# Storing each result tile as two 64-partition halves, on SyncE's and ScalarE's DMA queues

## The diff under test

Each of the 16 stores becomes two. SyncE issues the one of partitions 0 to 63 after the same wait as before; ScalarE, after everything else in its program, waits for the same additions and issues the one of partitions 64 to 127. Each engine waits for its own 16 stores at the end, on a semaphore of its own. `HD` is 64 and `P` is 128.

```diff
+        out_act_done = sem("out_act_done")
@@ SyncE @@
                         sp.wait_ge(dve_evac, p.evac0 + n + 1)
-                        sp.dma_start(outT[m * P:(m + 1) * P, t0:t0 + HALF], x[:, m, t0:t0 + HALF]).then_inc(out_done, 16)
+                        sp.dma_start(outT[m * P:m * P + HD, t0:t0 + HALF], x[0:HD, m, t0:t0 + HALF]).then_inc(out_done, 16)
             sp.wait_ge(out_done, 16 * B * 2 * DT)
@@ ScalarE, at the end of its program @@
+            for p in phases:
+                if p.name == "out":
+                    for n in range(p.n_banks):
+                        m, t0 = n // 2, p.b * S + n % 2 * HALF
+                        act.wait_ge(dve_evac, p.evac0 + n + 1)
+                        act.dma_start(outT[m * P + HD:(m + 1) * P, t0:t0 + HALF],
+                                      x[HD:P, m, t0:t0 + HALF]).then_inc(out_act_done, 16)
+            act.wait_ge(out_act_done, 16 * B * 2 * DT)
```

## The computation

```python
# x: (2, 768, 512), gated: (2, 768, 512), w_out: (512, 512)
v_s = np.einsum('ts,bsd->btd', w_sg, v_n) + b_sg[None, :, None]
gated = u * v_s
return (x + gated @ w_out).astype(np.float32)
```

## The kernel as it stood

| | before |
|---|---|
| time, median of 3 runs | 355.75 us (355.08 to 356.0) |
| time of the profiled execution | 355.76 us |
| its span in the trace | 354.0 us |
| PE (TensorE matmul) busy | 347.0 us, 98% |
| DVE (VectorE) busy | 249.6 us, 70% |
| ACT (ScalarE) busy | 154.8 us, 44% |
| POOL (GpSimd) busy | 152.7 us, 43% |
| granted TensorE clock | 9 (90% or more of full speed) in all 40 slices |
| last step of the chain that ended last | 351.14 us, 0.56 us, DVE x L1166 |
| 16 stores outT<-x on SyncE's queue | 192.0 KB each, median 1.9 us from issue to landing |

### Profiler output for the unedited kernel

The page is one execution under the profiler, slowest core; times in us unless marked ns, Lnnn a source line. Parts: engine busy times, 40 slices in busy tenths (PEclk is TensorE's granted clock), DMA queues, the critical chain, the costliest instruction groups (busy, mean ns, idle before and its releaser), DMA issues.

```text
span 354.0 us, 6451 instructions
## 1 busy us (share of the span) xinstructions
PE 347.0 (98%) x2546; PEld 320.9 (91%) x2546; DVE 249.6 (70%) x351; ACT 154.8 (44%) x261; POOL 152.7 (43%) x111
## 2 busy tenths in 40 slices
PE   7999989999999999999999999999999999999996
PEld 5788878879999999999988888998899999999996
DVE  4868787876498887999658542891487499983604
ACT  1365745677522312463335342755329737232000
POOL 2225562425888860574058032498960047000000
PEclk9999999999999999999999999999999999999999
DMA  7984637600491300120165105043420000000404
GB/s 257 392 287 157 203 133 227 203 8 25 144 343 48 113 0 1 48 72 31 30 203 139 31 15 164 0 133 106 142 89 2 0 11 13 1 2 0 172 7 178
DMA packets 19757, 36.56 MB, mean 103 GB/s; under 512 B 2320, under 2 KB 7568, under 8 KB 19728
## 3 DMA queue, kind: packets, MB, share of 16 engines
q1 hardware_dynamic: 19584, 36.12, 31.0%
q10 hardware_dynamic: 144, 0.04, 0.1%
HBM read 33.00 MB, written 3.15 MB: 102 GB/s over the span
## 4 chain that ended last, share of the span: by engine, by line
PE 88%; DVE 5%; issue 3%; DMA 2%; ACT 1%; SPq 0%; DVEq 0%; ACTq 0%
PE bank L651 58%; PE ypair L651 18%; PE bank L619 5%; DVE am L978 2%; DMA stage<-in_w_theta 2%; PE bank L707 1%; PE ypair L593 1%; DVE x L968 1%; PE ypair L583 1%; PE bank L606 1%; PE bank L552 1%; DVE frac L1057 1%; ACT sin L775 1%; PE bank L568 1%; DVE st L988 1%
## 5 line engine op out<-in xcount | busy, mean ns | idle before, releaser
L651 PE MATMUL bank<-wtok,ring 128*128 128x384 f32 x216 | 39.3, 334 | 0.0
L651 PEld LDWEIGHTS bank<-wtok,ring 128*128 128x128 f32 x216 | 37.6, 188 | 0.2
L996 DVE TENSOR_TENSOR ring<-x,ring 128x512 fp32r<-128x512 f32 (+1 forms) x20 | 24.6, 1252 | 16.9 <-ACT ring L794 16.6
L651 PE MATMUL bank<-sgop,ring 128*128 128x384 f32 x198 | 35.8, 335 | 0.0
L651 PE MATMUL bank<-aop,ring 128*128 128x384 f32 x198 | 35.4, 334 | 0.0
L996 DVE TENSOR_TENSOR ring<-zr,ring 128x512 fp32r<-128x512 f32 x24 | 30.5, 1300 | 6.9 <-ACT ring L794 6.7
L651 PEld LDWEIGHTS bank<-sgop,ring 128*128 128x128 f32 x198 | 34.3, 188 | 0.5 <-DVE ring L996 0.4
L651 PEld LDWEIGHTS bank<-aop,ring 128*128 128x128 f32 x198 | 34.4, 188 | 0.0
L1213 POOL TENSOR_TENSOR sgop<-stage,sgop 128x768 fp32r<-128x768 f32 (+1 forms) x11 | 22.8, 2096 | 24.6 <-ACT sgop L827 24.6
L1201 POOL TENSOR_TENSOR zr<-xn,cos 128x512 f32<-128x512 f32 x12 | 16.0, 1336 | 33.8 <-ACT cos L784 33.8
L794 ACT ACTIVATE ring<-x 128x512 fp32r<-128x512 f32 (+1 forms) x20 | 14.0, 713 | 24.7 <-PE bank L651 24.7
(11 more groups left out here) (153 smaller groups left out, 841.3 us busy)
## 6 DMA issues: line engine op xcount, KB each, us to landing
stage<-in_w_sgT SPq DMA_DIRECT2D x9, 384.0 KB, 3.0
q_in<-in_qT SPq DMA_DIRECT2D x12, 256.0 KB, 3.4
kT_in<-in_kT SPq DMA_DIRECT2D x12, 256.0 KB, 4.0
k_in<-in_k SPq DMA_DIRECT2D x12, 256.0 KB, 4.0
v_in<-in_v SPq DMA_DIRECT2D x12, 256.0 KB, 3.1
outT<-x SPq DMA_DIRECT2D x16, 192.0 KB, 1.9
stage<-in_w_tok_rT SPq DMA_DIRECT2D x6, 384.0 KB, 6.2
stage<-in_w_sgT SPq DMA_DIRECT2D x12, 192.0 KB, 2.5
```

The lines of the kernel that those rows point to most:

```text
L651: mm = pe.matmul(banks[p.bank0 + n][:, 0:cols], still[a], move[w], start=(k == 0 and j == 0 and (p.name not in ("tok", "sg") or p.fresh)), ...
L996: dve.tensor_tensor(ring[:, r % RING, 1, 0:n], src, ring[:, r % RING, 0, 0:n], ALU.subtract).then_inc(split_lo, 1)
```

## On the chip

The kernel needs nearly the same time, 0.25% more.

The changed kernel takes 356.57 us (median of 17 runs, 356.07 to 357.89) against 355.90 us for the kernel before (17 runs, 355.08 to 356.33). The medians are 0.67 us apart. The ratio of the times is 1.0025 with a 95% interval of 1.0018 to 1.0032, which is about 0.9 us (0.64 to 1.14): slower, where no change was forecast. The time lies 0.27 us above the range, whose upper end was 356.3 us.

A forecast was written before the change was run, and what follows sets the result against it. TensorE was taken to set the pace until 351.1 us, leaving only a tail of about 1.9 us to change. Its terms summed to -0.17 to +0.1 us, about zero, giving 355.7 us (355.1 to 356.3, 8 times in 10).

The forecast's parts named there:

- the place: Tail after the last addition (351.14 to 351.70 us): only this, about 1.9 us or 0.5% of the time, can move the end.
- ScalarE's stores of the first batch: Behind ScalarE's last rounding: they pile up and leave in a burst, but land before the tail, under TensorE's work.
- the price of a half: Last store's issue and completion: halved issue starts data up to 0.17 us earlier; against it ScalarE's 0.08 us and two completions.
- the issue: Issue of the last store, 0.33 us: if halved for 64 partitions, data starts up to 0.17 us earlier.
- ScalarE's issue and the second completion: In the tail: ScalarE's issue takes 411 ns instead of 332, 0.08 us more; the later of two completions counts.
- two halves move side by side like one store: Last store's 0.6 us of data: one store fills the DMA engines at 350 to 400 GB/s, so halves gain nothing.
- what lies outside the trace: Time beyond the span, which ends at 354.0 us: the prediction gave it no term.
- The sum: All terms of the tail together: between -0.17 and +0.1 us, so about zero.
- the starting point: Time of the kernel before from which the forecast counted: 355.75 us.
- The rival that was named: Last half on ScalarE's queue lands after 3.0 us instead of 1.9, making 356.85 us; given little, slower by over 0.3%: 0.05.

## Looking back

### Why the prediction was wrong

The changed kernel took 356.57 us where 355.7 us (355.1 to 356.3) was forecast. The main cause is that the last store's two 64-partition halves took 0.57 us longer from the last addition to the end of the trace than the whole store had.

**What was right: the place.** The forecast said that only the stretch behind the last addition can move the end, since the earlier stores run under TensorE's matmuls. With 15 stores split and only the last one whole, the kernel took 356.05 us, a ratio of 1.0003 (0.9993 to 1.0013) to the kernel before. ScalarE's stores of the first batch did leave in a burst at its last rounding (335.9 to 341.1 us) and cost nothing that shows.

**What failed first: the price of a half.** The forecast took one thing that could shrink, the issue (0.33 us for 128 partitions, perhaps half for 64), and allowed at most 0.1 us of loss for ScalarE's issue and the second completion. The issue grew instead, to 0.47 us on SyncE and 0.50 on ScalarE, for half as many partitions. The data began 1.09 us after the issue instead of 0.82. This belongs to the main cause of the measured loss: **a store of 64 partitions is slower than one of 128 with twice the bytes, and two at once are slower still.** Either half alone, the other not stored at all, landed after 2.1 us, where the whole 192 KB landed after 1.9 us; with both, the later landed after 2.4 us. The stretch from the last addition to the end of the trace grew from 2.86 to 3.43 us, by 0.57 us, and halves of the same bytes and on the same two queues, but cut by tokens with all 128 partitions in each, brought it back to 2.91 us. The time of that kernel was 355.93 us (ratio 0.9993, 0.9978 to 1.0008), lower than its tail and the time outside its trace account for, so scatter helped it. Every cut here was at partition 64: whether the number of partitions counts or which ones they are, no run shows.

**What failed second: that two halves move side by side like one store.** The forecast said that the whole store already fills the DMA engines (350 to 400 GB/s for 0.6 us) and that two halves would gain nothing there. They lost: 0.9 us for the same bytes. Issued at the same moment, ScalarE's half began to move about 0.45 us behind SyncE's: alone its data came 1.10 us after the issue, in the pair about 1.54. SyncE's half moved at 198 GB/s while it had the engines to itself. One half of 64 partitions alone took 0.6 us for 96 KB, as long as the whole store for 192, and never went over 287 GB/s; one of 128 partitions by 192 tokens took 0.45 us for the same 96 KB and reached 338 to 348. The Trainium skill bears on this. Its page "SBUF — State Buffer" (section "Door 1: The DMA port swizzle (why `[64,N]` ≈ `[32,N]`)") says that partitions 0 to 63 lie behind 8 of the 16 ports that DMA uses and 64 to 127 behind the other 8, and its section "Can I just issue two DMAs to hit both halves?" answers: "No." By that a half has half the rate, and a pair is no faster than its parts in a row; it gives 6% more than a single transfer for a pair. The trace agrees on the half alone (96 KB in 0.6 us, against 192 KB in 0.6) and on the order, one behind the other. In size it differs: 192 KB in 0.9 us against 96 KB in 0.6 us is a third more rate for the pair, not 6%. And ScalarE's half, once SyncE's was nearly done, moved at 369 GB/s from 64 partitions, about the rate of the whole store. So the port rule alone does not give this burst. No run here looks at the ports themselves, and why the second half waits and then moves fast stays open.

**What failed third: that what lies outside the trace stays as it is.** The sum had no term behind the end of the span. The device time has 1.74 us more than the span in the kernel before (1.69 to 1.79 in 31 runs) and 1.94 us in the changed one (1.89 to 1.98 in 17). With whole stores issued and awaited by ScalarE alone it was 1.93 us; with the change's own stores, but SyncE waiting for both semaphores, it was 1.74 us again. So 0.19 us come from ScalarE's having the last wait.

**The sum.** 0.57 us of tail and 0.19 us outside the trace make 0.76 us; the measured ratio says 0.64 to 1.14 us. The forecast had -0.17 to +0.1. Another 0.15 us of the miss is the starting point: the forecast counted from the 355.75 us of three runs, and the median of 17 is 355.90.

**The rival that was named.** The way to slower in the forecast was ScalarE's queue landing after 3.0 us, as its one load of a table did at the start. ScalarE's queue is no slower: with all stores whole and from it, they land after 1.9 us, SyncE's figure. That the outcome lay on that side came from the shape of the halves and from the last wait. In the pair ScalarE's half did land later than SyncE's, after 2.4 us against 2.1, but alone it landed after 2.1 us.

**What the profiled execution alone would have misled about.** It shows 2.1 us of difference. Of these, 1.43 us lie before the last addition, and in the chain of waits 1.26 us of them are there when the load of `w_theta` lands, up to where both kernels have the same program. The mean span less the tail is 351.35 us after and 351.36 us before, known to about 0.3 us, so nothing shows any of it to be the change's.

What stays open: why the issue of a store with 64 partitions holds the engine's instruction stream for 0.47 us where one with 128 takes 0.33, why ScalarE's half starts 0.45 us behind SyncE's, and by what mechanism ScalarE's last wait adds its 0.19 us; all three are measured, none is explained by a row. The split of the tail into the 64 partitions alone (0.21 to 0.28 us) and the pair (0.29 to 0.36 us) rests on one trace for each kernel. In these, the median issue of the 16 stores lies within 0.04 us of the last store's, and the median landing is the same to 0.1 us.

### What to carry to other kernels

Before a final store is split between two queues, look at what bounds it. Here 0.33 us of issue and half a microsecond before data moves did not shrink with the bytes, and a cut through the partitions made both longer, and the transfer too. Half the bytes in one store of 128 partitions landed only 0.3 us sooner (1.6 us against 1.9), and two such halves on two queues gained nothing over the whole store (tail 2.91 us against 2.86). If a transfer must be cut, cut it along the free dimension (the tokens here) and keep all 128 partitions. When a change adds a wait at the end of another engine's program, compare the time less the span as well as the rows, and compare tails and heads apart: the start-up loads scatter by more than such a change moves.

### What the runs showed of the hardware that was not expected

- The issue of a store with 64 partitions by 384 numbers takes 0.47 us alone, at the end of the kernel, on either engine (medians of all 16: 0.466 us on SyncE, 0.513 on ScalarE); one with 128 partitions takes 0.33 to 0.34 us, with 384 numbers in each partition on either engine or with 192 on SyncE, and 0.37 us with 192 on ScalarE beside SyncE. The Trainium skill, "DMA: Bandwidth & Descriptors" (section "Issuing engines are not separate DMA queues"), says that issuing on several engines saves only sequencer time; here, with 64 partitions, even that was lost, 0.47 and 0.50 us side by side against 0.33.
- A store of 96 KB lands after 1.6 us with 128 partitions and after 2.1 us with 64, both alone on SyncE's queue; 192 KB with 128 partitions lands after 1.9 us.
- Of two 64-partition halves issued at the same moment on two queues, the second began to move about 0.45 us behind the first, and then ran at 369 GB/s where the first ran at 198.
- Time that no row shows depends on the engine that waits last: 1.73 to 1.75 us (means) for SyncE in the kernel before and three others, 1.93 to 1.95 us for ScalarE in four.
